# Loads spread over the steps of a pair in ScalarE's queue, with GpSimd's sums ahead of its keys and queries

**Profile.** The page is one execution under the profiler, slowest core; times in us unless marked ns, Lnnn a source line. Parts: engine busy times, 40 slices in busy tenths (PEclk is TensorE's granted clock), DMA queues, the critical chain, the costliest instruction groups (busy, mean ns, idle before and its releaser), DMA issues. The chain is left out here.

```text
span 977.8 us, 14606 instructions
## 1 busy us (share of the span) xinstructions
PE 876.1 (90%) x5408; PEld 717.0 (73%) x5408; DVE 452.6 (46%) x543; ACT 341.8 (35%) x623; POOL 344.0 (35%) x209
## 2 busy tenths in 40 slices
PE   3787979797889797987899999999999999999998
PEld 3565757476667575765675588999999989989997
DVE  4856758575578476755783442121221221221211
ACT  4644536454455364544562333111111121111110
POOL 5956656655485466564800474000000000000000
PEclk9988989998899899998999999999999999999999
DMA  6779668956978699679766730000000000000101
GB/s 241 206 174 249 161 158 231 243 150 169 235 191 206 150 250 219 176 175 226 182 149 144 247 117 1 21 13 1 33 1 1 32 0 0 32 0 0 33 1 32
DMA packets 47743, 118.56 MB, mean 121 GB/s; under 512 B 10336, under 2 KB 14432, under 8 KB 47712
## 3 DMA queue, kind: packets, MB, share of 16 engines
q1 hardware_dynamic: 34464, 73.30, 29.1%
q10 hardware_dynamic: 13248, 44.83, 16.4%
HBM read 56.75 MB, written 4.72 MB: 63 GB/s over the span
## 5 line engine op out<-in xcount | busy, mean ns | idle before, releaser
L493 DVE TENSOR_REDUCE neg_max<-trio 128x1 f32<-128x1152 f32 x144 | 194.5, 1351 | 73.3 <-PE trio L290 72.4
L327 PE MATMUL solo<-pT,v_keysA 128*64 128x256 f32 x576 | 170.4, 408 | 50.7 <-DMA pT<-stage 50.7
L406 ACT ACTIVATE probs<-trio,neg_max 128x1152 f32<-128x1152 f32 x144 | 175.5, 1218 | 43.2 <-issue 25.7
L503 DVE STREAM_TRANSPOSE stage<-probs 128x768 f32<-128x768 f32 x144 | 139.5, 969 | 90.8 <-DMA pT<-stage 78.5
L819 DVE SCALAR_TENSOR_TENSOR hT<-trio,hT 128x384 fp32r<-128x384 f32 x96 | 53.5, 557 | 274.4 <-ACT hT L763 274.4
L676 PE MATMUL trio<-w_hi,hT 128*128 128x512 f32 x576 | 179.1, 392 | 0.0
L327 PE MATMUL solo<-pT,v_keysB 128*64 128x256 f32 x576 | 170.4, 408 | 0.0
L763 ACT ACTIVATE hT<-trio 128x384 fp32r<-128x384 f32 x96 | 47.3, 492 | 306.2 <-PE trio L665 306.2
L327 PEld LDWEIGHTS solo<-pT,v_keysA 128*64 128x64 f32 x576 | 64.8, 142 | 97.0 <-DMA pT<-stage 54.9
L418 ACT ACTIVATE pT<-solo 128x384 f32<-128x384 f32 x144 | 71.0, 493 | 178.3 <-PE solo L306 160.8
L665 PE MATMUL trio<-uT_hi,w_hi 128*128 128x384 f32 x384 | 131.0, 341 | 0.0
(11 more groups left out here) (79 smaller groups left out, 1235.5 us busy)
## 6 DMA issues: line engine op xcount, KB each, us to landing
pT<-stage SPq DMA_DIRECT2D x256, 120.0 KB, 6.8
pT<-stage SPq DMA_DIRECT2D x256, 96.0 KB, 6.3
k_rawA<-in_k_dram ACTq DMA_DIRECT2D x16, 576.0 KB, 8.3
k_rawB<-in_k_dram ACTq DMA_DIRECT2D x16, 576.0 KB, 11.0
w_raw<-in_moe_w_ch_dram SPq DMA_DIRECT2D x16, 512.0 KB, 9.7
q_rawA<-in_q_dram ACTq DMA_DIRECT2D x14, 576.0 KB, 9.2
q_rawB<-in_q_dram ACTq DMA_DIRECT2D x14, 576.0 KB, 12.4
v_keysA<-in_v_dram ACTq DMA_DIRECT2D x16, 288.0 KB, 2.8
```

The costliest lines, as they stand in the source:

```text
L327: mm = pe.matmul(ps_out[x * D:(x + 1) * D, 0:2 * P].rearrange("p (a n) -> p a n", a=4), v_keys[x][p][:, kt, :], pT[w][:, :, kt, s:s + 2, : ...
L406: nc.scalar.activation(probs[(p + t) % 2][:, :].rearrange("p (c n) -> p c n", c=3), score_banks(p, t), ACT.Exp, bias=neg_max[:, t:t + 1], ...
L493: nc.vector.tensor_reduce(neg_max[:, t:t + 1], score_banks(p, t), XY, ALU.max, negate=True).then_inc(max_ready, 1)
L503: nc.vector.transpose(stage[w][:, :, :, SLOT[t], :].rearrange("p c k n -> p k c n"), probs[(p + t) % 2][:, 0:LATE_KTS * P] .rearrange("p ( ...
```

**Old kernel.**

- median of 3 runs: 972.54 us
- profiled execution, and its span: 979.65 us, 977.8 us
- TensorE busy: 876.1 us (90%)
- VectorE, ScalarE, GpSimd busy: 452.6, 341.8, 344.0 us
- moves and other transfers of SyncE's queue (q1): 73.30 MB, 29.1% of 16 engines' span
- loads of ScalarE's queue (q10): 44.83 MB, 16.4%

**Task.**

```python
q, k, v: (4, 8, 1152, 64) float32
q_pool = q.reshape(B, H, S // 2, 2, D).mean(axis=3)
scores = scale * np.matmul(q_pool, k.transpose(0, 1, 3, 2))
scores = scores - np.max(scores, axis=-1, keepdims=True)
attn = np.exp(scores)
attn = attn / (np.sum(attn, axis=-1, keepdims=True) + 1e-09)
attn_out = np.matmul(attn, v)
...
xt = x.transpose(0, 2, 1)
h = xt @ U @ V
u = x + h.transpose(0, 2, 1)
ch = np.maximum(u @ w_ch1, 0.0) @ w_ch2
return (u + ch)
```

**Modification.** Before, queries of both heads are loaded at step 3, and values and keys behind step 8. After, ScalarE issues the queries at steps 3 and 4, the keys at steps 5 and 6, and the values at step 8; the first pair has a list of its own. GpSimd adds the queries of both heads first, then splits the keys of both, then the queries, with a sum buffer for each head. One split of the first pair's keys goes from GpSimd to VectorE. The moves are issued from a list of routes.

```diff
@@ -86,7 +86,7 @@
             LATE_KTS = 6
             k_raw = [sb(f"k_raw{x}", [P, S]) for x in "AB"]
             q_raw = [sb(f"q_raw{x}", [P, 2, SQ]) for x in "AB"]
-            q_sum, q_scaled = sb("q_sum", [P, SQ]), sb("q_scaled", [P, SQ])
+            q_sum = [sb(f"q_sum{x}", [P, SQ]) for x in "AB"]
             kT = [[sb(f"kT{x}{p}", [P, S], F32R) for p in range(2)] for x in "AB"]
             qT = [[[sb(f"qT{x}{p}_{h}", [P, QCOLS], F32R) for h in ("hi", "lo")] for p in range(2)] for x in "AB"]
             v_keys = [[sb(f"v_keys{x}{p}", [P, NKT, D]) for p in range(2)] for x in "AB"]
@@ -129,7 +129,10 @@
             VALUES_AT = {0: (0, 6, 9), 1: (0, 0, 2), 2: (0, 2, 4), 3: (0, 4, 6),
                          4: (1, 6, 9), 5: (1, 0, 2), 6: (1, 2, 4), 7: (1, 4, 6)}
             COPY_AT = {3: 0, 7: 1}
-            Q_LOADS_AT, TURN_AT = 3, 8
+            TURN_AT = 8
+            ROUTES = [(a, c) for a in range(4) for c in range(4)]
+            LOADS_AT = {3: "qA", 4: "qB", 5: "kA", 6: "kB", 8: "v"}
+            FIRST_LOADS_AT = {0: "next k", 2: "v", 5: "qA", 6: "qB", 8: "k"}
             MID = NQT - 1
 
             def tiles(i, t):
@@ -179,12 +182,11 @@
                     if w == 0 and not (isinstance(i, int) and i == 0):
                         sp.wait_ge(out_full, 2 * i - 1)
                     sp.wait_ge(staged, NQT * i + (4, NQT)[w])
-                    for a in range(4):
-                        for c in range(4):
-                            sp.dma_start(pT[w][c * BLOCK:(c + 1) * BLOCK, a, 0:LATE_KTS, :, :]
-                                         .rearrange("p k s n -> p (k s n)"),
-                                         stage[w][a * BLOCK:(a + 1) * BLOCK, c, :, :, :]
-                                         .rearrange("p k s n -> p (k s n)")).then_inc(moved[w][p], 16)
+                    for a, c in ROUTES:
+                        sp.dma_start(pT[w][c * BLOCK:(c + 1) * BLOCK, a, 0:LATE_KTS, :, :]
+                                     .rearrange("p k s n -> p (k s n)"),
+                                     stage[w][a * BLOCK:(a + 1) * BLOCK, c, :, :, :]
+                                     .rearrange("p k s n -> p (k s n)")).then_inc(moved[w][p], 16)
 
                 for x in range(2):
                     load_q(x, 0)
@@ -216,11 +218,8 @@
                 nc.gpsimd.memset(oT[:, SQ:SQ + HALF], 0.0).then_inc(zeros_set, 1)
 
                 pool.wait_ge(q_in[1], 16)
-                nc.gpsimd.tensor_tensor(q_scaled[:, :], q_raw[1][:, 0, :], q_raw[1][:, 1, :], ALU.add
+                nc.gpsimd.tensor_tensor(q_sum[1][:, :], q_raw[1][:, 0, :], q_raw[1][:, 1, :], ALU.add
                                         ).then_inc(q_added[1], 1)
-                pool.wait_ge(k_hi[1], 1)
-                nc.gpsimd.tensor_tensor(kT[1][0][D:P, :], k_raw[1][D:P, :], kT[1][0][D:P, :].bitcast(F32), ALU.subtract
-                                        ).then_inc(k_cut[1], 1)
 
                 def cut_keys(x, j, p):
 
@@ -231,20 +230,23 @@
                     nc.gpsimd.tensor_tensor(kT[x][p][D:P, :], k_raw[x][D:P, :], kT[x][p][D:P, :].bitcast(F32),
                                             ALU.subtract).then_inc(k_cut[x], 1)
 
+                def add_queries(x, j):
+
+                    pool.wait_ge(q_in[x], 16 * (j + 1))
+                    nc.gpsimd.tensor_tensor(q_sum[x][:, :], q_raw[x][:, 0, :], q_raw[x][:, 1, :], ALU.add
+                                            ).then_inc(q_added[x], 1)
+
                 def cut_queries(x, j, p):
 
-                    pool.wait_ge(q_in[x], 16 * (j + 1))
                     at = slice(x * HALF, x * HALF + SQ)
-                    nc.gpsimd.tensor_tensor(q_sum[:, :], q_raw[x][:, 0, :], q_raw[x][:, 1, :], ALU.add
-                                            ).then_inc(q_added[x], 1)
                     pool.wait_ge(q_added[x], j + 1)
-                    nc.gpsimd.tensor_tensor(q_scaled[:, :], q_sum[:, :], scales[:, :].broadcast_to([P, SQ]), ALU.mult
+                    nc.gpsimd.tensor_tensor(q_sum[x][:, :], q_sum[x][:, :], scales[:, :].broadcast_to([P, SQ]), ALU.mult
                                             ).then_inc(q_step, 1)
                     pool.wait_ge(q_step, 2 * (j - 1) + x + 1)
-                    nc.gpsimd.tensor_tensor(qT[x][p][0][:, at], q_scaled[:, :], ones[:, :].broadcast_to([P, SQ]),
+                    nc.gpsimd.tensor_tensor(qT[x][p][0][:, at], q_sum[x][:, :], ones[:, :].broadcast_to([P, SQ]),
                                             ALU.mult).then_inc(q_hi[x], 1)
                     pool.wait_ge(q_hi[x], j + 1)
-                    nc.gpsimd.tensor_tensor(qT[x][p][1][:, at], q_scaled[:, :], qT[x][p][0][:, at].bitcast(F32),
+                    nc.gpsimd.tensor_tensor(qT[x][p][1][:, at], q_sum[x][:, :], qT[x][p][0][:, at].bitcast(F32),
                                             ALU.subtract).then_inc(q_cut[x], 1)
 
                 def pair(m, p, first, last):
@@ -256,13 +258,14 @@
                         pool.wait_ge(k_cut[1], 1)
                     else:
                         pool.wait_ge(scores_full, tiles(i, 0))
-                        pool.wait_ge(k_cut[1], i + 1)
+                        pool.wait_ge(q_cut[1], i + 1)
+                    for x in range(2):
+                        add_queries(x, i + 1)
+                    for x in range(2):
+                        cut_keys(x, i + 1, 1 - p)
+                        pool.wait_ge(k_cut[x], i + 2)
                     for x in range(2):
                         cut_queries(x, i + 1, 1 - p)
-                    for x in range(2):
-                        if x == 1:
-                            pool.wait_ge(k_cut[0], i + 2)
-                        cut_keys(x, i + 1, 1 - p)
 
                 each_pair(pool, pair)
 
@@ -444,15 +447,29 @@
                 for x in range(2):
                     at = slice(x * HALF, x * HALF + SQ)
                     act.wait_ge(q_added[x], 1)
-                    nc.scalar.activation(qT[x][0][0][:, at], (q_sum, q_scaled)[x][:, :], ACT.Copy, scale=SCALE
+                    nc.scalar.activation(qT[x][0][0][:, at], q_sum[x][:, :], ACT.Copy, scale=SCALE
                                          ).then_inc(q_hi[x], 1)
                     act.wait_ge(k_in[x], 16)
                     nc.scalar.activation(kT[x][0][:, :], k_raw[x][:, :], ACT.Copy).then_inc(k_hi[x], 1)
                 for x in range(2):
                     load_v(x, 0, 0)
-                for x in range(2):
-                    act.wait_ge(k_cut[x], 1)
-                    load_k(x, 1)
+                def loads(what, i, p):
+
+                    for x in range(2):
+                        if what == "next k":
+                            act.wait_ge(k_cut[x], i + 1)
+                            load_k(x, i + 1)
+                        if what in ("q" + "AB"[x], "q"):
+                            act.wait_ge(q_added[x], i + 2)
+                            load_q(x, i + 2)
+                        if what in ("k" + "AB"[x], "k"):
+                            act.wait_ge(k_cut[x], i + 2)
+                            load_k(x, i + 2)
+                    if what == "v":
+                        if not (isinstance(i, int) and i == 0):
+                            act.wait_ge(out_full, 2 * i)
+                        for x in range(2):
+                            load_v(x, i + 1, 1 - p)
 
                 def pair(m, p, first, last):
                     i = 2 * m + p
@@ -462,19 +479,9 @@
                         if t in COPY_AT and not first:
                             copy_out(i - 1, COPY_AT[t])
                         copy_probs(i, t, first)
-                        if t == Q_LOADS_AT and more:
-                            for x in range(2):
-                                act.wait_ge(q_added[x], i + 2)
-                                load_q(x, i + 2)
-                    if not last:
-                        if not first:
-                            act.wait_ge(out_full, 2 * i)
-                        for x in range(2):
-                            load_v(x, i + 1, 1 - p)
-                    if more:
-                        for x in range(2):
-                            act.wait_ge(k_cut[x], i + 2)
-                            load_k(x, i + 2)
+                        what = (FIRST_LOADS_AT if first else LOADS_AT).get(t, "")
+                        if what and (more or (what == "v" and not last)):
+                            loads(what, i, p)
 
                 each_pair(act, pair)
                 for w in range(2):
@@ -534,19 +541,22 @@
                     op.then_inc(x_ready, 1)
 
                 dve.wait_ge(q_in[0], 16)
-                nc.vector.tensor_tensor(q_sum[:, :], q_raw[0][:, 0, :], q_raw[0][:, 1, :], ALU.add
+                nc.vector.tensor_tensor(q_sum[0][:, :], q_raw[0][:, 0, :], q_raw[0][:, 1, :], ALU.add
                                         ).then_inc(q_added[0], 1)
                 dve.wait_ge(q_hi[0], 1)
```

(7 more changed lines are left out.)

**Outcome.** Run time went down by 6.6%.

The changed kernel takes 908.67 us (median of 4 runs, 905.92 to 910.77) against 972.69 us for the kernel before, measured beside it (median of 4, 967.8 to 978.38): a ratio of 0.9338, 95% interval 0.9278 to 0.9398. That is 64.0 us less. Beside the first four experiments the kernel before took 983.89 us (median of 13, 966.49 to 996.45), beside the last two 972.9 us (median of 7, 955.79 to 986.2), so each run is read beside the median of its own time. Kernels that load all of the keys behind the values scatter by up to 4%, their longer runs at a lower granted clock, and the others by under 1%; the ratios compare faster runs alone, and of these the former take 956 to 980 us and the latter 899 to 911.

The account below looks back on a forecast made before the run. It took VectorE's step 4 wait for on-chip moves to bound attention: 5.4 us a pair, about 1 us staying, so 4.4 us in 15 pairs, 66 us, from 972.5 to about 905 us, range 878 to 945.

Parts of the forecast that it names:

- the loads beside this group: Values and keys, started after step 8 beside the second moves, make VectorE wait at step 4: 64.6 us in 400 us.
- the feared case: Queries and keys delay the first moves, so step 0 waits too: two waits of 4 us a pair, about 1011 us.
- 5.4 us of VectorE's wait a pair: At step 4, VectorE's wait for the second moves: 64.6 us in 400 us, taken per pair.
- 1 us of it: Part of VectorE's wait for moves expected to stay each pair, leaving 4.4 us saved in each of 15 pairs.
- TensorE's slower steps after the long waits: TensorE's steps behind long waits for moves may give some more gain; no size given.
- GpSimd's new order: Both sums, then both keys, take about 13 us from the pair's start, freeing the buffers before step 6's load.
- its 26 us of transfers: Transfers take about 26 us a pair; a pair near 28 us is close to that, so about 1 us of wait stays.

Follow-up runs that it names:

- the first four experiments: Changed kernel with keys back behind values, 981.86 us; all loads put back, 975.53 us; GpSimd's order put back, 905.52 us; loads in twos, 909.22 us.
- the last two: Kernel before without 8/9 of the later keys' columns, 906.43 us; changed kernel with VectorE's two small row-sum operations moved from step 1 to 6, 900.57 us.

**Why the prediction was right.**

**The cause.** Twice in the nine steps of a pair of heads SyncE's queue moves the turned probabilities from `stage` to `pT`; the second group starts when a pair ends, and VectorE may not write its part of `stage` at step 4 of the next pair before it has landed. The prediction was that the loads beside this group make it late, and that starting queries and keys elsewhere saves the wait. The gain of 64.0 us (972.69 to 908.67 us) comes from the new place of the key loads: 1.18 MB a pair no longer start together with the second group of moves. With the keys put back behind the values, and the rest of the change kept, the kernel took 981.86 us, beside 983.89 us for the kernel before, and VectorE's wait for moves was back at 79.1 us. With the kernel before left as it was but for 8/9 of the later keys' bytes, it took 906.43 us, beside 972.9, and the wait was 1.6 us. So it is the bytes in flight beside the moves, and not the issues in ScalarE's queue, that made the moves late. No run moved the keys and nothing else, but the queries' spread and GpSimd's order were each taken back without losing the gain (below). Both queues' packets are counted on the same 16 engines: the moves of 96 KB, the first group, and 120 KB, the second, landed a median of 6.3 and 6.8 us after their issue before, and 4.9 and 2.8 us after the change.

The issues of moves in the kernel before, with their KB and median us to landing:

```profile
pT<-stage SPq DMA_DIRECT2D x256, 120.0 KB, 6.8
pT<-stage SPq DMA_DIRECT2D x256, 96.0 KB, 6.3
```

Those of the changed kernel, and its loads of keys:

```profile
pT<-stage SPq DMA_DIRECT2D x256, 120.0 KB, 2.8
pT<-stage SPq DMA_DIRECT2D x256, 96.0 KB, 4.9
k_rawA<-in_k_dram ACTq DMA_DIRECT2D x16, 576.0 KB, 7.1
k_rawB<-in_k_dram ACTq DMA_DIRECT2D x16, 576.0 KB, 8.2
```

The second group now lands in 2.8 us, while the first, beside which queries and keys now run, has the longer 4.9 us. It is due six steps after its issue. The prediction feared a second wait a pair, at step 0, for this group; such waits did arise, five of them with 5.65 us in all, where the feared case had 4 us in each of 15 pairs, and VectorE's waits for moves are 13.2 us in all. The Trainium skill, "DMA: Bandwidth & Descriptors", section "Queues, rings and completion order", says that each DMA engine takes turns, packet by packet, among the queues that have work for it; the landing times agree with it, but no row here shows the turns themselves.

**The sum.** The prediction took 5.4 us of VectorE's wait a pair, left 1 us of it, and so came to 66 us in 15 pairs (which from 972.5 leaves 906.5, where it wrote about 905). The whole stage shows 78.5 us before and 13.2 after, over 16 pairs 4.9 and 0.8 us. The terms are close, and the difference, 65.3 us, is nearly the measured 64.0. That the match is so close is in part luck: two changes in VectorE's time that the sum left out nearly cancel. Its waits for TensorE's scores and ScalarE's probabilities fell by 6.8 and 9.7 us (68.1 to 61.3, 12.2 to 2.5), and one small operation on the row sums grew by 16.3 us in all. Its lines in the kernel before and after (count, busy us, mean ns, idle before):

```profile
L510 DVE TENSOR_SCALAR row_sum<-row_sum 128x9 f32<-128x9 f32 x16 | 6.4, 400 | 0.0
L517 DVE TENSOR_SCALAR row_sum<-row_sum 128x9 f32<-128x9 f32 x16 | 22.7, 1421 | 0.0
```

**TensorE's clock, a gain the prediction left without a size.** The prediction said only that TensorE's slower steps after the long waits may give some more. In the kernel before, TensorE's granted clock fell after a long wait. The stretches of the kernel before are one wait, the eight us behind it, and the six us after that (us; busy us and count of TensorE, its weight load, VectorE, ScalarE and GpSimd; granted clock, busy share of the transfer engines, GB/s):

```profile
317.00:326.00 9.00, 2.79 (x31) 2.12 (x27) 0.86 (x1) 2.81 (x5) 6.00 (x3) 0.91 1.04 239
326.00:334.00 8.00, 8.00 (x51) 6.32 (x52) 5.35 (x5) 2.71 (x5) 0.00 (x0) 0.67 0.76 166
334.00:340.00 6.00, 5.70 (x46) 4.83 (x46) 4.39 (x5) 3.25 (x8) 4.48 (x4) 1.00 0.00 0
```

TensorE stood idle for 6.21 us, and then worked without a pause at a mean granted clock of 0.67, a mixture of its two levels, 1.2 and 2.4 GHz, before it was back at 1.00. At full clock the work of these 8.00 us would have taken 0.67 x 8.00 = 5.4 us, an estimate, so by this estimate the wait, the longest of the trace, cost 2.6 us behind its end too. What all such waits cost in this way isn't measured; over the whole kernel the same 5408 matmuls kept TensorE busy 876.1 us before and 856.5 us after, and how much of these 19.6 us lay on the path isn't shown. Two of TensorE's matmuls, before and behind it:

```profile
316.67 0.38 PE L327 MATMUL solo<-pT,v_keysA 128*64 128x256 f32 x1
...
326.48 0.63 PE L327 MATMUL solo<-pT,v_keysA 128*64 128x256 f32 x1
```

The changed kernel's stretches are granted the full clock almost throughout:

```profile
100.00:200.00 100.00, 92.76 (x726) 69.80 (x727) 82.40 (x83) 60.10 (x108) 70.85 (x44) 1.00 0.96 232
200.00:300.00 100.00, 94.83 (x737) 72.09 (x735) 81.61 (x85) 60.11 (x110) 71.72 (x43) 1.00 0.91 235
300.00:400.00 100.00, 91.86 (x717) 69.42 (x715) 80.53 (x79) 58.82 (x105) 66.01 (x42) 0.98 0.93 230
```

**A loss that the prediction didn't see.** VectorE's small sum on the row sums, 128x9 elements, went from a median of 131 ns to 1.69 us, and it lies between two row maxima. With it moved to a step where GpSimd is idle, the kernel took 900.57 us, 8.1 us below the changed kernel's 908.67 us of another time, and ScalarE's wait for row maxima fell from 14.2 to 0.6 us. So some 8 us of the gain were probably given back at this place.

**A part that wasn't needed.** The prediction held that GpSimd's new order frees the key buffers in time for the new loads. They were free in time by the old order too: with it and the new loads the kernel took 905.52 us (903.75 to 907.2), and the keys of head B were out of their buffer 4.8 us before the load into it. GpSimd starts on a pair at step 8 of the pair ahead; in that run its old order took 20.4 us from there to the end of keys B (283.17 to 303.58 us), and the load of step 6 came 25.2 us after the start. The order alone, with the loads at their old steps, gave 975.53 us beside 983.89. Nor does it matter that queries and keys come singly: with both queries at step 3 and both keys at step 5 the kernel took 909.22 us.

**A reason that doesn't hold.** The prediction left 1 us of wait a pair, since a pair near 28 us is close to its 26 us of transfers. A pair of the changed kernel does last about 28.4 us (step 8's turn at 290.17 us, the next at 318.60), but the transfers are not what holds it: with the loads at their old places and 8/9 of the later keys' bytes gone the time was 906.43 us, no shorter than the 905.52 us with all bytes, the loads at their new steps and GpSimd's old order, at 75 to 79% busy transfer engines instead of 93 to 97%. What does hold it no run shows; TensorE is busy 92 to 95 of every 100 us in the rows of the changed kernel above, and VectorE's row maxima wait 61.3 us for its scores, far more than VectorE waits for moves.

**What to carry to other kernels.**

Look at what starts together with a transfer that someone waits for: a prefetch with a whole pair of time to spare can take the engines from a move that is due in five steps, and here starting it two or three steps earlier cost nothing, since its buffer was already free. The idle tenths in the transfers' row, next to stretches at nine tenths, were the sign that there was room. When the wait on a trace is nearly as long as the time won, test that it is the bytes: cut them without moving anything.

**What the runs showed of the hardware.**

A tiny operation on VectorE lasted as long as GpSimd's instruction beside it. VectorE's sum on the row sums in the changed kernel:

```profile
296.92 2.60 DVE L517 TENSOR_SCALAR row_sum<-row_sum 128x9 f32<-128x9 f32 x1
```

GpSimd's instruction at that time, and the next:

```profile
296.84 2.64 POOL L230 TENSOR_TENSOR kTB<-k_rawB,kTB 64x1152 fp32r<-64x1152 f32 x1
299.56 1.15 POOL L243 TENSOR_TENSOR q_sumA<-q_sumA,scales 128x576 f32<-128x576 f32 x1
```

The sum began 0.08 us after GpSimd's split, and ended at 299.52 us, 0.04 us after the split did; with GpSimd idle it takes 0.13 us. The median by kernel: 131 ns before, 1.69 us in the changed kernel, 132 ns with the keys put back (where GpSimd mostly waits for keys at that step), 131 ns with the sum at step 6. VectorE's row maxima, over 128x1152 elements, took 1.35 us on average in both kernels. The Trainium skill, "SBUF — State Buffer", section "Who interferes with whom", says that VectorE and GpSimd share a pair of ports, that a `tensor_scalar` in a two-port mode wants it, that whoever comes first holds it for its whole instruction, and that `tensor_reduce` never contends on trn2. The sum's end with GpSimd's split and the unchanged row maxima agree; no row shows the mode in which the sum ran.
